# Softmax shares tile by tile, work of the first block moved to GpSimd, and three feed-forward units begun before their last input

## What was changed

- Row sum, reciprocal and the guard for empty rows go tile by tile, not pair by pair. In the lead GpSimd forms the sum plus 1e-9, and VectorE only the reciprocal, a tick later.
- In the lead GpSimd, and not VectorE, forms the low parts of head 1's k and q and of the first three chunks (pairs of heads) of the feed-forward input.
- q is rounded ahead of k on ScalarE; VectorE forms q's low part first, and the first score matmuls start before k's low part is there. Score matmuls go by k part, and by half within it.
- Units 0, 1 and 2 are begun on the first three of their four input chunks within the lead, and the units themselves add the fourth. The banks are shifted by two, so that unit 0's is not one that holds scores; the lead has 29 ticks instead of 32, and the three units' weights are split three ticks earlier, counted from the end of the lead.
- The orders within a tick on ScalarE, VectorE and GpSimd change, in the lead (the exponential now stands before the division) and behind it; later blocks' attention is spread over 56 units instead of 58, and the places of the tiles are weighted otherwise.

```diff
-LEAD = HEAD_TILES + 8
+LEAD = HEAD_TILES + 5
...
+START_TICKS = [HEAD_TILES + ahead for ahead in (1, 2, 3)]
+BUSY_SLOTS = 56
...
-    return [10, 8][block > 1] if slot % UNITS < FC else 10
+    return [8, 9][block > 1] if slot % UNITS < FC else 10
...
-SHARE = MASK[1::2]
-NORM = later([SHARE[t // 2] for t in range(len(TILES))], 1, 1, (0, 0))
-TURN = later(NORM, 1, 1, (1, 2), (0, 1))
+SHARE = later(MASK, 1, 0)
+NORM = later(SHARE, 0, 1)
+TURN = later(NORM, 2, 1, (0, 0), (0, 1))
 UPPER = later(TURN, 0, 0)
 LOWER = later(UPPER, 0, 1)
-VALUE = later_head([LOWER[FINAL_TILE[h]] for h in range(HEADS)], 2, 1)
+VALUE = later_head([LOWER[FINAL_TILE[h]] for h in range(HEADS)], 1, 2)
...
-SPLIT_QK = [0 if h < 2 else SCORE[FINAL_TILE[h - 2]] + choose(FINAL_TILE[h-2], 1, 1) for h in range(HEADS)]
-SPLIT_V = [1 if h < 2 else VALUE[h - 2] + choose(FINAL_TILE[h-2], 2, 0) for h in range(HEADS)]
+SPLIT_QK = [0 if h < 2 else SCORE[FINAL_TILE[h - 2]] + choose(FINAL_TILE[h-2], 1, 0) for h in range(HEADS)]
+SPLIT_V = [0 if h < 2 else VALUE[h - 2] + choose(FINAL_TILE[h-2], 1, 0) for h in range(HEADS)]
...
-            return bank[:, group % BANKS]
+            return bank[:, (group + 2) % BANKS]
...
-            def empty_rows(pair):
-
...
+            def empty_rows(t):
+
+                i = t % PROBS
+                pool.wait_ge(edge_ready, t + 1)
...
+            def lead_sum(t):
+                i = t % PROBS
+                pool.wait_ge(masked, t + 1)
+                nc.gpsimd.tensor_scalar(den[:, i:i + 1], total[:, i:i + 1], 1e-9, None, ALU.add).then_inc(lead_den, 1)
+
+            def lead_x(chunk):
+                pool.wait_ge(x1_hi_ready, chunk + 1)
+                nc.gpsimd.tensor_tensor(x1_lo[:, chunk, 0:BLOCKS[0]], x_raw[:, chunk % 2, 0:BLOCKS[0]],
+                                        f32(x1_hi[:, chunk, 0:BLOCKS[0]]), ALU.subtract).then_inc(lead_x1, 1)
 
             for tick in range(TICKS):
                 if tick < LEAD:
-                    for h in SPLIT_V_AT[tick]:
-                        lower_v(h)
-                    if tick == LEAD - 3:
-                        for unit in range(3):
-                            lower_unit(unit)
-                    for p in (SHARE_AT + [[]] * 1)[tick + 1]:
+                    for t in MASK_AT[tick]:
+                        if t < HEAD_TILES:
+                            lead_sum(t)
+                    for p in MASK_AT[tick]:
                         empty_rows(p)
                     for h in SPLIT_QK_AT[tick]:
                         lower_qk(h)
+                    if tick == LEAD - 6:
+                        for unit in range(3):
+                            lower_unit(unit)
+                    for chunk in CHUNK_AT[tick]:
+                        if chunk < PAIRS - 1:
+                            lead_x(chunk)
+                    for h in SPLIT_V_AT[tick]:
...
-                act.wait_ge(k_loaded[x], 16 * (h // 2) + 16)
-                nc.scalar.activation(k_hi[:, x], k_raw[x][:], ACT.Copy).then_inc(k_hi_ready, 1)
                 act.wait_ge(q_loaded[x], 16 * (h // 2) + 16)
                 nc.scalar.activation(q_st[x][:, q_slots(h)], q_raw[x][:, 0:job.length],
                                      ACT.Copy).then_inc(q_hi_ready, 1)
+                act.wait_ge(k_loaded[x], 16 * (h // 2) + 16)
...
             for tick in range(TICKS):
                 if tick < LEAD:
-                    if tick == LEAD - 3:
+                    for h in CORR_AT[tick]:
+                        correction(h)
+                    for t in UPPER_AT[tick]:
+                        upper_prob(t)
+                    for h in SPLIT_QK_AT[tick]:
+                        upper_qk(h)
+                    if tick == LEAD - 6:
                         for unit in range(3):
                             upper_unit(unit)
-                    for h in CORR_AT[tick]:
-                        correction(h)
-                    for h in SPLIT_QK_AT[tick]:
-                        upper_qk(h)
-                    for t in UPPER_AT[tick]:
-                        upper_prob(t)
+                    for t in EXP_AT[tick]:
+                        exponent(t)
+                    for chunk in CHUNK_AT[tick]:
+                        upper_x(chunk)
                     for t in NORM_AT[tick]:
                         normalise(t)
-                    for t in EXP_AT[tick]:
...
+                    if before and before[2] == 1 and before[3] > FC and before[3] % 2:
+                        upper_y(before[0], before[1], (before[3] - FC) // 2)
                     before = slot_of(tick - 1)
                     if before and before[3] < FC:
                         gate(before[0], before[1], before[2])
+                    for t in EXP_AT[tick]:
+                        exponent(t)
+                    for chunk in CHUNK_AT[tick]:
+                        upper_x(chunk)
+                    for h in CORR_AT[tick]:
+                        correction(h)
+                    for t in NORM_AT[tick]:
+                        normalise(t)
                     for h in SPLIT_QK_AT[tick]:
                         upper_qk(h)
-                    before = slot_of(tick - 1)
...
-                    for t in EXP_AT[tick]:
-                        exponent(t)
                     for h in SPLIT_V_AT[tick]:
                         upper_v(h)
-                    for h in CORR_AT[tick]:
-                        correction(h)
-                    for chunk in CHUNK_AT[tick]:
-                        upper_x(chunk)
                     now = slot_of(tick)
                     if now and now[0] + 3 < len(BLOCKS) * SLOTS:
...
-            def shares(pair):
-                cols = slice(2 * pair % PROBS, 2 * pair % PROBS + 2)
-                dve.wait_ge(masked, 2 * pair + 2)
-                nc.vector.tensor_scalar(den[:, pair % (PROBS // 2)], total[:, pair % (PROBS // 2)], 1e-9, None,
-                                        ALU.add).then_inc(den_ready, 1)
-                dve.wait_ge(den_ready, pair + 1)
-                if pair >= 2:
-                    dve.wait_ge(prob_ready, 2 * pair - 2)
-                nc.vector.reciprocal(rinv[:, cols], den[:, pair % (PROBS // 2), 0:2]).then_inc(rinv_ready, 1)
+                                               op1=ALU.mult, accum_out=total[:, i:i + 1]).then_inc(masked, 1)
+
+            def share(t):
+                i = t % PROBS
+                if t < HEAD_TILES:
+                    dve.wait_ge(lead_den, t + 1)
+                else:
+                    dve.wait_ge(masked, t + 1)
+                    nc.vector.tensor_scalar(den[:, i:i + 1], total[:, i:i + 1], 1e-9, None, ALU.add).then_inc(den_ready, 1)
+                    dve.wait_ge(den_ready, t - HEAD_TILES + 1)
+                if t >= PROBS:
+                    dve.wait_ge(prob_ready, t - PROBS + 1)
+                nc.vector.reciprocal(rinv[:, i:i + 1], den[:, i:i + 1]).then_inc(rinv_ready, 1)
...
                 dve.wait_ge(corr_ready, h + 1)
+                if job.block == 0 and job.pair >= 2:
...
                         row_maximum(t)
                         threshold(t)
                     for h in ADD_AT[tick]:
                         add_halves(h)
+                    for t in SHARE_AT[tick]:
+                        share(t)
                     for t in LOWER_AT[tick]:
                         lower_prob(t)
                     for t in MASK_AT[tick]:
                         mask(t)
-                    for p in SHARE_AT[tick]:
-                        shares(p)
                     for chunk in CHUNK_AT[tick]:
-                        lower_x(chunk)
+                        if chunk >= PAIRS - 1:
+                            lower_x(chunk)
                 else:
...
                     h = 2 * tile.job + x
-                    if t == FIRST_TILE[h] and h < 2:
-                        pe.wait_ge(first_lo, 2 * h + 2)
+                    if t == FIRST_TILE[h] and h == 0:
+                        pe.wait_ge(first_lo, 1)
+                        pe.wait_ge(k_hi_ready, 1)
...
                 if score_before(t) is not None:
                     pe.wait_ge(masked, score_before(t) + 1)
-                for half in range(2):
-                    steps = [(x, k) for x in heads for k in (k_hi, k_lo)]
-                    for i, (x, k) in enumerate(steps):
+                for i, (x, k) in enumerate([(x, k) for k in (k_hi, k_lo) for x in heads]):
+                    if t == 0 and i == 1:
+                        pe.wait_ge(first_lo, 2)
+                    for half in range(2):
                         last = nc.tensor.matmul(scores_of(t)[:, half], q_st[x][:, tile_columns(t, x)],
                                                 k[:, x, half * HALF:half * HALF + HALF],
-                                                start=(i == 0), stop=(i == len(steps) - 1))
+                                                start=(i == 0), stop=(i == 2 * len(heads) - 1))
                 last.then_inc(scores_ready, 1)
 
...
```

(109 more changed lines are left out.)

20 lines of the change are left out of this document (8 added, 12 removed).

## The program it belongs to

```python
scores = scale * q @ k.T                      # 4 batches x 8 heads x 576 rows, head size 64
thresh = max(scores) - tau                    # row by row
scores = where(scores >= thresh, scores, -1e9)
attn = exp(scores - max(scores))
attn = attn / (sum(attn) + 1e-9)
x = (attn @ v) laid out as 2304 tokens x 512
h = x @ w_in;  x = (h * clip(h + 3, 0, 6) / 6) @ w_out      # 512 -> 2048 -> 512
h = x @ w_in2; y = relu(h)**2 @ w_out2                      # 512 -> 2048 -> 512
```

## Baseline

| | us |
|---|---|
| median of three runs | 1131.77 (1131.54 to 1132.01) |
| profiled execution | 1131.47 |
| its span, first to last instruction | 1129.7 |
| TensorE busy | 1073.9 (95%) |
| ScalarE busy | 778.1 (69%) |
| VectorE busy | 733.4 (65%) |
| GpSimd busy | 632.8 (56%) |

### One profiled run, no edit

How to read it: one execution, slowest core, us unless ns; L and a number is a source line. 1 busy time by engine, 2 the same in 40 slices (tenths; PEclk the granted TensorE clock), 3 DMA queues, 4 the chain that set the end, 5 groups by cost and what they waited for, 6 DMA issues and landing times.

```text
span 1129.7 us, 17621 instructions
## 1 busy us (share of the span) xinstructions
PE 1073.9 (95%) x5776; PEld 950.6 (84%) x5776; DVE 733.4 (65%) x1666; ACT 778.1 (69%) x1370; POOL 632.8 (56%) x658
## 2 busy tenths in 40 slices
PE   4676999999999999999999999999999999999998
PEld 3565998899988888888888888888888888899998
DVE  5886768787576787775666777664656666433322
ACT  4776878887777877786676877675667666555543
POOL 1234666676756655666465656565456544366664
PEclk9878999999999999999999999999999999999999
DMA  4112444353534333335333333335233223344442
GB/s 147 42 49 72 137 145 130 103 161 114 164 120 133 108 108 123 102 117 151 100 117 109 123 110 124 119 113 153 90 109 111 84 82 84 94 140 123 130 124 92
DMA packets 76843, 128.57 MB, mean 114 GB/s; under 512 B 8656, under 2 KB 26064, under 8 KB 76752
## 3 DMA queue, kind: packets, MB, share of 16 engines
q1 hardware_dynamic: 76320, 127.04, 37.1%
q10 hardware_dynamic: 432, 0.39, 0.2%
HBM read 122.68 MB, written 4.72 MB: 113 GB/s over the span
## 4 chain that ended last, share of the span: by engine, by line
PE 84%; DVE 9%; ACT 4%; issue 3%; DMA 0%; ACTq 0%; DVEq 0%
PE bank L780 22%; PE bank L782 21%; PE bank L781 21%; PE scores L750 6%; PE turned L762 5%; PE pv L774 3%; PE pv L775 3%; DVE top L594 2%; ACT prob L480 2%; PE turned L760 2%; DVE p_lo L622 1%; DVE prob L607 1%; PE pv L772 1%; DVE den L613 1%; DVE g_lo L657 1%
## 5 line engine op out<-in xcount | busy, mean ns | idle before, releaser
L406 POOL TENSOR_TENSOR w_lo<-w_raw,w_hi 128x512 fp32r<-128x512 f32 x320 | 412.3, 1296 | 170.4 <-ACT w_hi L467 166.3
L780 PE MATMUL bank<-x_hi,w_hi 128*128 128x512 f32 (+1 forms) x640 | 240.4, 376 | 1.5 <-DVE g_lo L657 0.8
L780 PE MATMUL bank<-g_hi,w_hi 128*128 128x512 f32 (+1 forms) x640 | 239.5, 374 | 1.5 <-DVE g_lo L657 1.3
L782 PE MATMUL bank<-x_hi,w_lo 128*128 128x512 f32 (+1 forms) x640 | 236.7, 370 | 0.0
L782 PE MATMUL bank<-g_hi,w_lo 128*128 128x512 f32 (+1 forms) x640 | 236.4, 369 | 0.0
L781 PE MATMUL bank<-g_lo,w_hi 128*128 128x512 f32 (+1 forms) x640 | 235.4, 368 | 0.0
L781 PE MATMUL bank<-x_lo,w_hi 128*128 128x512 f32 (+1 forms) x640 | 235.3, 368 | 0.0
L467 ACT ACTIVATE w_hi<-w_raw 128x512 fp32r<-128x512 f32 x320 | 200.5, 627 | 39.9 <-PE bank L782 39.2
L473 ACT ACTIVATE prob<-scores,edge 128x576 f32<-128x576 f32 x132 | 98.0, 742 | 108.1 <-DVE edge L600 107.6
L594 DVE TENSOR_REDUCE top<-scores 128x1 f32<-128x576 f32 x132 | 99.8, 756 | 107.8 <-PE scores L750 107.2
L413 POOL TENSOR_TENSOR above<-edge,top 128x2 f32<-128x2 f32 x72 | 14.0, 194 | 271.7 <-DVE edge L600 271.7
(11 more groups left out here) (65 smaller groups left out, 1778.4 us busy)
## 6 DMA issues: line engine op xcount, KB each, us to landing
w_raw<-weights SPq DMA_DIRECT2D x320, 256.0 KB, 2.8
k_raw<-k_in SPq DMA_DIRECT2D x64, 288.0 KB, 2.8
v_raw<-v_in SPq DMA_DIRECT2D x64, 160.0 KB, 2.2
yT<-y_out SPq DMA_DIRECT2D x12, 256.0 KB, 3.2
q_raw<-q_in SPq DMA_DIRECT2D x14, 192.0 KB, 2.9
q_raw<-q_in SPq DMA_DIRECT2D x16, 160.0 KB, 2.8
q_raw<-q_in SPq DMA_DIRECT2D x16, 128.0 KB, 2.7
q_raw<-q_in SPq DMA_DIRECT2D x16, 96.0 KB, 2.7
```

The source lines that it names most:

```text
L406: nc.gpsimd.tensor_tensor(w_lo[:, slot], w_raw[:, slot], f32(w_hi[:, slot]), ALU.subtract).then_inc(w_lo_ready, 1)
L780: nc.tensor.matmul(out, w_hi[:, slot, i], moving_hi, start=first, stop=False)
L782: return nc.tensor.matmul(out, w_lo[:, slot, i], moving_hi, start=False, stop=last)
```

## Expected

The prediction took VectorE as the fullest engine in the lead and TensorE as all but full behind it. Savings of 3.3 + 7 + 0.8 + 3.2 = 14 us gave 1118 us, range 1109 to 1127.

## Measured

The kernel now needs 1.5% less time.

The changed kernel takes 1114.95 us (median, 1113.38 to 1115.64) against 1131.72 us (1131.54 to 1132.01): ratio 0.985, 95% interval 0.9833 to 0.9867, 16.8 us saved. The forecast was 1118 us within 1109 to 1127.

A forecast was written before the change was run, and what follows sets the result against it.

The forecast's parts named there:

- VectorE's work in the lead: In the lead, sums and low parts leave VectorE (5.3 us) and twelve more reciprocals come (2.0 us): 3.3 us less.
- The exponential ahead of the division: In the lead, the exponential before a single division removes some 40% of VectorE's 17 us of idle time: 7 us.
- The start: At the lead's beginning, the first score matmul no longer waits for k's low part: 0.8 us.
- The drain behind the last mask: After block 0's last mask, splitting three units' weights earlier gives back some 2 us, as much as tile-by-tile division wins.
- The early start of three units: Behind the last mask, work of units 1 and 2 moved into the lead saves 2 x 1.6 = 3.2 us.
- Nothing behind the lead: Behind the lead, TensorE is all but full, so no gain was counted there.
- The strongest way to the other side: In the full stretch, new orders and tighter spread cost TensorE 0.08 us per unit, 20 us: 1138 us; slower, chance 0.07.

## Review

### Why the prediction was right in sum and wrong in its terms

**The main cause.** 14 us were forecast, to 1118 us; 16.8 us came, to 1114.95. They come from two places, about half each. The first is the lead, the start in which the first block's attention runs alone ahead of the first feed-forward unit: its last mask ends at 89.1 us instead of 97.3, 8.2 us earlier. What shortens it works only in combination. With the division put ahead of the exponential again the kernel took 9.5 us longer, and the last mask ended at 100.3 us; with the sums and low parts given back to VectorE it took 4.0 us longer; and the exponential put first in the kernel before, with divisions still in pairs, made that kernel 4.5 us longer. The division tile by tile alone, in the kernel before, was not tried. The second place is behind the lead, where two moved ticks (steps of the schedule) carry most of the other 8.6 us: a later head's k and q are split one unit earlier, and the product with v comes one unit later. With those two put back alone the kernel took 1124.69 us instead of 1114.95; with the old orders within a tick and the old spread put back besides, 1121.65 us, 6.7 us longer. What made the remaining 1.9 us was not traced.

**VectorE's work in the lead: right.** The prediction took 3.3 us off VectorE's busy time in the lead; it fell by 4.0 us, from 71.5 to 67.5. Given back to VectorE, the sums and low parts cost 4.0 us of time for 8.1 us of busy time, so VectorE sets the lead's pace only in part.

**The exponential ahead of the division: right in kind, too large.** The forecast was that 40% of VectorE's 17 us of idle time in the lead, 7 us, would go. It fell by 3.7 us, from 17.2 to 13.5. VectorE's wait for the exponential, ahead of the mask, did fall, from 11.8 to 6.3 us, but its other waits rose from 2.9 to 5.2 us; 1.9 us of these are one wait of a reciprocal for the sum that GpSimd now makes. TensorE's transposes wait 20.1 us in the lead, as before (20.2), 9.4 us of it now for the division. The step also left out that the place pays only with the division tile by tile: in the kernel before, with divisions still in pairs, the swap alone took 4.5 us longer.

**The start: not decided.** The first score matmul no longer waits for k's low part; 0.8 us were forecast, and 0.5 us came. But in six runs with the same start it lies anywhere between 8.1 and 8.9 us (8.6 before), so one profile cannot show this term.

**The drain behind the last mask: about right.** From the last mask to the last input chunk of the first unit the forecast counted no change, earlier splits of weights against the gain of dividing tile by tile. It took 12.2 us instead of 13.2.

**The early start of three units: wrong.** 3.2 us were forecast for the matmuls of units 1 and 2 that move into the lead. Without the early start the kernel took 1115.28 us, against 1114.95. The step that failed is the belief that TensorE's matmuls set the stretch out of which they were moved. From ScalarE's first operation on the result of unit 0, its gate, to that on unit 3, the stretch is set by a wait for the threshold of the next block's second tile and then by ScalarE's queue, in which the gates stand among the first tiles of the next block's attention: it took 12.4 us with 48 matmuls in it and 12.5 us with 68, and ScalarE was busy 10.0 us in both. TensorE waited instead: 1.98 us for a mask (1.34 without the early start), 1.64 us for a division and 1.26 us for a low part (neither there without it). Behind the last two of these waits its granted clock fell to the lower level (0.50, 1.2 GHz, from 110.5 to 112.0 us; 0.86 over the stretch instead of 1.00).

**Nothing behind the lead: wrong.** This step made good what the others missed, and that the sum came out is to that extent luck. TensorE looked full there, at 9 tenths in every slice, and the view of busy time hid what could be had: matmuls overlap in the records, so that a late start shows as little idle time or none. The changed kernel gains 5.6 us between the last mask of block 0 and the end of block 0, and 3.3 us in blocks 1 to 3. The old spread alone put back gave 1114.42 us, the old orders alone 1114.51 us, the two old ticks alone 1124.69 us. With the old ticks TensorE waited 10.8 us by name in block 0's units instead of 6.8, and the growth is in waits for low parts made just ahead of their use. These 4.0 us are about half of the 7.5 us by which that stretch grew; the spacing of the matmuls shows the rest: against the median spacing of their shapes they are 16.9 us late instead of 9.4. Which of the two ticks it is was not tried.

**The strongest way to the other side, new waits from orders and a tighter spread: did not happen.** Put back alone, the orders change the time by 0.4 us and the spread by 0.5, both inside the spread of the runs.

So the lead gave 8 us where 11 were forecast, the early start gave none of its 3, and the stretch that was counted as nothing gave the rest.

### What to carry to other kernels

Before counting matmuls moved out of a stretch as time saved, look which engine's chain sets that stretch: here it took 12.4 us with 48 matmuls and 12.5 us with 68. A schedule that makes its operands just before their use can lose time even where TensorE shows as full; moving the making a step earlier and the use a step later is cheap to try, and here, both together, was worth more than reordering the work within a step (9.7 us against 0.4). The spacing of the matmuls shows such a loss where their busy time does not. A swap that pays in one schedule (the exponential ahead of a division tile by tile, 9.5 us) can cost in another (ahead of divisions in pairs, 4.5 us), so an order and the grain that it needs are best tried together.

### What the runs showed of the hardware

A small sum on VectorE can take as long as the rest of the GpSimd operation beside it. In the kernel before, the sum of a pair has three columns and takes from 0.149 to 1.384 us; in the changed kernel, the sum of a tile has one column and never takes over 0.158 us. The line of that sum in the kernel before (duration in ns, least, median, most):

```profile
L613 DVE TENSOR_SCALAR den<-total x72: 149/312/1384, 16.7 to 969.5; 128x3 f32<-128x3 f32 x72
```

and in the changed kernel, where those behind the lead are VectorE's:

```profile
L635 DVE TENSOR_SCALAR den<-total x120: 140/154/158, 103.9 to 946.3; 128x1 f32<-128x1 f32 x120
```

Of the 72, the 61 that began while a GpSimd operation ran took 0.55 us in the mean, the others 0.17; of the 120, 89 began so and took 0.15 us like the rest. Of the 61, 39 began with over 0.2 us of the GpSimd operation still to run, and each of these ended 0.02 to 0.03 us after it. In sum VectorE spent 35.4 us on the 72 and 18.4 us on the 120. The Trainium skill, "SBUF — State Buffer", section "Who interferes with whom", says that a `tensor_scalar`, as this sum is, can enter a mode that takes the port pair shared with GpSimd, and that whoever issues first gets the pair for the whole instruction while the other is blocked. The trace agrees for three columns: the 39 above ended just behind the GpSimd operation, and with the exponential alone put ahead in the kernel before, a sum took 1.42 us beside a GpSimd operation of 1.41 us that began 0.02 us earlier. One column was never held up here.
